# Seven pads of 64 to 96 bytes between the SBUF tensors of an attention and MLP kernel

## The edit

Seven unused tensors between the others.

Six of the pads are 16 floats a partition (64 bytes) and one is 24 (96 bytes). They are declared and never read or written. Names say what they stand below. No instruction, wait or order differs.

```diff
--- before.py
+++ after.py
@@ -271,11 +271,13 @@
         def both(name, shape, dt=F32):
             return top.enter_context(nc.sbuf_tensor(name, shape, dt))
 
+
         win_hi = both("win_hi", [P, KC, DF], F32R)
         with ExitStack() as raw:
 
             win_raw = raw.enter_context(nc.sbuf_tensor("win_raw", [P, KC, DF], F32))
         win_lo = both("win_lo", [P, KC, DF], F32R)
+        both("below_w_out", [P, 16])
         with ExitStack() as raw:
             wout_raw = raw.enter_context(nc.sbuf_tensor("wout_raw", [P, FT, DM], F32))
         wout_lo = both("wout_lo", [P, FT, DM], F32R)
@@ -285,6 +287,7 @@
         rt = [both("rt_early", [9 * EARLY, P]), both("rt_late", [9 * (PAIRS - EARLY), P])]
 
 
+        both("below_x", [P, 16])
         early = ExitStack()
 
         def sb0(name, shape, dt=F32):
@@ -311,6 +314,7 @@
             return one.enter_context(nc.sbuf_tensor(name, shape, dt))
 
         qk_a = sb1("qk_a", [P, 2, 2, S])
+        sb1("below_qk_b", [P, 16])
         qk_b = sb1("qk_b", [P, 2, 2, S])
         minus_s = sb1("minus_s", [P, max(RING) + 1, 2, SIDE])
         prob = sb1("prob", [P, 2, 4, S])
@@ -320,7 +324,9 @@
 
         sum_all = [sb1("sum_early", [P, 9, EARLY]), sum_late]
         rec_all = [sb1("rec_early", [P, 9, EARLY]), rec_late]
+        sb1("below_p_turned", [P, 24])
         pt = sb1("pt", [P, 2, NT, S])
+        sb1("below_v", [P, 16])
         v_st = sb1("v_st", [P, 2, NT, D])
         xt = sb1("xt", [P, 2, SIDE])
 
@@ -342,10 +348,12 @@
         t_hi = sb2("t_hi", [P, SEVEN, 3, HALF_M], F32R)
         m_sb = sb2("m_sb", [P, 2, CHUNKS * TB])
         s_sb = sb2("s_sb", [P, 2, 3, HALF_T])
+        sb2("below_gates", [P, 16])
         with ExitStack() as early_h:
             h_first = early_h.enter_context(nc.sbuf_tensor("h_first", [P, CHUNKS * TB], F32))
         gh = sb2("gh", [P, 2, 7, HALF_T], F32R)
         gl = sb2("gl", [P, 2, 7, HALF_T], F32R)
+        sb2("below_tables", [P, 16])
         with ExitStack() as early_sums:
             t_raw = early_sums.enter_context(nc.sbuf_tensor("t_raw", [P, SEVEN, 3, HALF_M], F32))
         t_lo = sb2("t_lo", [P, SEVEN, 3, HALF_M], F32R)
```

## The computation

```python
q_rot, k_rot = (rotate(q), rotate(k))
scores = scale * np.matmul(q_rot, k_rot.transpose(0, 1, 3, 2))
scores = scores - np.max(scores, axis=-1, keepdims=True)
attn = np.exp(scores)
attn = attn / (np.sum(attn, axis=-1, keepdims=True) + 1e-09)
x = np.matmul(attn, v)            # then heads side by side: x is 2304 x 512
h = x @ w_in                      # 512 x 2048
sp = np.where(h > 20.0, h, np.log1p(np.exp(np.minimum(h, 20.0))))
g = h * np.tanh(sp)
return (g @ w_out).astype(np.float32)   # 2048 x 512
```

## Where the time went without the edit

| what | before |
|---|---|
| time, median of 3 runs | 611.15 us |
| the profiled execution's own time | 611.58 us |
| its span | 609.4 us |
| granted TensorE clock over the span | 1.0 |
| PE busy (matmuls) | 602.1 us, 99% of the span |
| PEld busy (weight loads) | 528.6 us, 87% |
| DVE, ACT, POOL busy | 77%, 66%, 41% |
| PE on the chain that ended last | 90% |
| `hidden`, three lines, 576 matmuls each | 276 to 277 ns of one |
| `project` moving `wout`, three lines, 360 each | 280 to 281 ns of one |
| `project` moving `t`, three lines, 162 each | 283 ns of one |
| `p_times_v`, 640 matmuls of 288 columns | 411 ns of one |
| scores, 640 matmuls of 288 columns | 427 to 428 ns of one |

### One profiled run, no edit

How to read it: one execution, slowest core, us unless ns; L and a number is a source line. 1 busy time by engine, 2 the same in 40 slices (tenths; PEclk the granted TensorE clock), 3 DMA queues, 4 the chain that set the end, 5 groups by cost and what they waited for, 6 DMA issues and landing times.

```text
span 609.4 us, 15370 instructions
## 1 busy us (share of the span) xinstructions
PE 602.1 (99%) x6066; PEld 528.6 (87%) x6066; DVE 466.2 (77%) x804; ACT 402.1 (66%) x632; POOL 247.7 (41%) x242
## 2 busy tenths in 40 slices
PE   8999999999999999999999999999999999999997
PEld 5666666666666679999999999999999999999997
DVE  6878878878878888989758768678587686686785
ACT  5977878877878889756564654736547555646451
POOL 3998888998998456201302203105004022022000
PEclk9999999999999999999999999999999999999999
DMA  7587767767765740102102102111021021020000
GB/s 275 160 252 213 216 202 206 212 213 243 207 208 164 198 115 2 35 1 70 35 2 70 34 7 62 34 37 37 29 69 34 0 69 34 0 69 0 34 0 35
DMA packets 44960, 59.19 MB, mean 97 GB/s; under 512 B 4976, under 2 KB 32688, under 8 KB 44912
## 3 DMA queue, kind: packets, MB, share of 16 engines
q1 hardware_dynamic: 44912, 58.54, 32.5%
HBM read 42.60 MB, written 9.51 MB: 86 GB/s over the span
## 4 chain that ended last, share of the span: by engine, by line
PE 90%; DVE 4%; DMA 2%; ACT 2%; POOL 1%; issue 1%; ACTq 0%; SPq 0%; DVEq 0%; POOLq 0%
PE ps_s L801 14%; PE ps_s L727 12%; PE ps_h L881 10%; PE ps_h L882 10%; PE ps_h L883 10%; PE ps_y L895 9%; PE ps_y L894 9%; PE ps_y L896 9%; PE ps_t L769 7%; DMA start_t<-start_in 1%; PE ps_t L787 1%; DMA wout_raw<-qk_in 1%; DVE m_sb L1271 1%; DVE gl L1329 1%; DVE m_sb L1283 1%
## 5 line engine op out<-in xcount | busy, mean ns | idle before, releaser
L881 PE MATMUL ps_h<-xb_h,win_hi 128*128 128x256 f32 x576 | 159.4, 277 | 0.0
L883 PE MATMUL ps_h<-xb_h,win_lo 128*128 128x256 f32 x576 | 159.2, 276 | 0.0
L882 PE MATMUL ps_h<-xb_l,win_hi 128*128 128x256 f32 x576 | 159.2, 276 | 0.0
L651 POOL TENSOR_TENSOR x_raw<-x_raw,y_sb 128x256 f32<-128x256 f32 x36 | 35.5, 1015 | 227.3 <-DMA y_sb<-r_early 130.4
L1078 ACT ACTIVATE m_sb<-m_sb 128x1024 f32<-128x1024 f32 x35 | 37.1, 1061 | 137.4 <-DVE m_sb L1271 137.1
L1181 DVE TENSOR_SCALAR_CACHE_REDUCE minus_s<-ps_s 128x576 f32<-128x576 f32 x144 | 106.0, 753 | 26.3 <-PE ps_s L727 23.9
L881 PEld LDWEIGHTS ps_h<-xb_h,win_hi 128*128 128x128 f32 x576 | 108.2, 188 | 0.5 <-issue 0.4
L882 PEld LDWEIGHTS ps_h<-xb_l,win_hi 128*128 128x128 f32 x576 | 108.1, 188 | 0.0
L883 PEld LDWEIGHTS ps_h<-xb_h,win_lo 128*128 128x128 f32 x576 | 108.1, 188 | 0.0
L894 PE MATMUL ps_y<-wout_hi,gh 128*128 128x256 f32 x360 | 101.2, 281 | 0.7 <-DVE gl L1329 0.4
L895 PE MATMUL ps_y<-wout_lo,gh 128*128 128x256 f32 x360 | 101.3, 281 | 0.0
(11 more groups left out here) (107 smaller groups left out, 1270.5 us busy)
## 6 DMA issues: line engine op xcount, KB each, us to landing
raw_b<-qk_in SPq DMA_DIRECT2D x15, 576.0 KB, 4.5
start_t<-qk_in SPq DMA_DIRECT2D x14, 576.0 KB, 4.3
v_st<-v_in SPq DMA_DIRECT2D x32, 160.0 KB, 2.8
x_transposed<-xt SPq DMA_DIRECT2D x64, 72.0 KB, 2.5
x_raw<-x_transposed SPq DMA_DIRECT2D x9, 512.0 KB, 3.8
y_out<-y_sb SPq DMA_DIRECT2D x18, 256.0 KB, 2.1
qk_b<-qk_a SPq DMA_DIRECT2D x29, 144.0 KB, 2.4
win_raw<-w_in SPq DMA_DIRECT2D x16, 256.0 KB, 4.4
```

What stands on the lines that cost most here:

```text
L881: nc.tensor.matmul(o, wh, xb_h[:, k, :], start=(k == 0), stop=False)
L882: nc.tensor.matmul(o, wh, xb_l[:, k, :], start=False, stop=False)
L883: mm = nc.tensor.matmul(o, wl, xb_h[:, k, :], start=False, stop=(k == KC - 1))
```

## Expected

TensorE was taken to bound the kernel, with only read collisions to remove: 611.15 - 8.0 (projection) - 2.8 (times V) = 600.4 us, then 600.9 us as DVE may give a little back; range 598.5 to 606.0 us.

## On the chip

New time over old: 1.0081, so slower.

The changed kernel takes 616.24 us (median of 4 runs, 615.88 to 616.49) against 611.1 us before (4 runs): a ratio of 1.0081, with a 95% interval from 1.0064 to 1.0099. It is slower by 5.1 us. The profiled execution took 616.03 us, its span is 613.8 us against 609.4 us.

A forecast was written before the change was run, and what follows sets the result against it.

The forecast's parts named there:

- That TensorE sets the time there, at full clock: Where the change acts, TensorE bounds the kernel: PE 99% busy, 90% of the chain of waits, clock 1.0.
- The places of the tensors modulo 128: Start addresses before the change, assumed rounded up to 32 bytes: hidden weights 0, x 64; `wout_hi`, tables and gates 64.
- The pitch of matmuls follows these places: Hidden layer and projection: 256 columns cost 6.7 ns more where places agree, about two thirds of that in a mixture.
- Projection, 8.0 us to save: Projection: 1134 matmuls save 5.5 ns each, 6.2 us; 432 that move `wout` alone save 4.2 ns each, 1.8 us.
- Product with V, 2.8 us to save: Attention's times-V: 249 ns a pair against 240 ns for score pairs; 9 ns saved on each of 320 pairs.
- The hidden layer and the transposes ... should not change: Hidden layer and transposes: operands already 64 bytes apart modulo 128, so no change in time was expected.
- The strongest way to the other side: Something else sets the projection's pitch, nothing saved; 320 score pairs lose 6.7 ns each: 613.3 us; chance of slower 0.04.

## Review

### Why the prediction was wrong

The forecast was 600.9 us, with 598.5 to 606.0 us, and 0.87 for faster. The kernel took 616.24 us.

- **That TensorE sets the time there, at full clock:** right. PE is 99% busy and the granted clock 1.0 in both, and a change of pitch came through to the end whole.
- **The places of the tensors modulo 128:** they follow from the sizes and the rounding that the prediction assumed; no trace shows an address. With starts rounded up to 32 bytes the loaded and moved operands of the hidden layer are 64 bytes apart before and after, and those of the projection are together before (two in three where `wout` moves, all where tables move) and apart after.
- **"The pitch of matmuls follows these places":** this step, on which the whole saving rests, failed. It compared three kinds of stretches (113.3, 117.5 and 120.0 ns), found that their order agrees with how many operands share a place, and took it for a law. The traces show the same hidden operands at both 113.3 and 117.7 ns: in the trace of the kernel before the hidden quarter at 228 us ran at 117.7 ns and all after 265 us at 113.3; in that of the changed kernel the other way about; another execution with the same instructions and addresses up to 265 us ran the quarter at 228 us at 113.3 ns; and with one matmul of 64 columns put ahead of every quarter of the kernel before, no address changed, the hidden layer fell to 117.7 ns and the kernel took 621.71 us.
- **Projection, 8.0 us to save:** 0.9 us measured. With all loads and moves 64 bytes apart, it runs at 117.8 ns throughout, about the pitch of the slow rhythm, not at the 113.3 ns that the prediction gave it. The 118.7 ns stretches (with tables) gained 0.9 ns a matmul, the 117.8 ns ones (`wout` alone) nothing.
- **Product with V, 2.8 us to save:** nothing. Twenty matmuls take 2.65 us before and after, although `pt` and `v_st` went from one place to 64 bytes apart. The term was also misread. The 249 ns a pair came from dividing by nine a stretch whose first step is 294 ns; the eight others are 242 or 243 ns, the pace of the scores (242 ns a pair, in the prediction 240 by rounded rows). There was no difference to explain.
- **"The hidden layer and the transposes ... should not change":** this is the error that turned the sign, and **the main cause of the outcome**: the hidden layer went from 113.3 to 117.7 ns a matmul, 31 quarters of 48, 6.5 us, against 0.9 us gained in the projection and a measured loss of 5.1 us in all. It was not looked at whether a stretch depends on the one ahead of it. Before, the projection ended in steps of 120 or 121 ns behind tables, or 113 or 114 ns behind `wout` alone, and the hidden stretch that followed ran at 113.3 ns; in the changed kernel it ends in steps of 118 or 119 ns and the hidden stretch runs at 117.7 ns. With only the two pads beside the gates, which leave x and the hidden weights exactly where they were, the kernel took 617.64 us against 611.35 us, so the hidden layer slowed without a new address of its own. With one extra matmul in the whole of the kernel before two quarters are slow and, behind a table stretch that has settled at 120 ns, all others are fast again (611.97 us).
- **The strongest way to the other side** (the pitch is set by something else and nothing is saved, the scores lose by being moved apart, 613.3 us) had its first half right. The loss came in the layer that was called untouched, not in the scores.
- **The range** took the three pitches as exact prices of one mechanism. Even then the place explanation rested on one trace that could not tell cause from coincidence: nothing in it varied a place with the rest held still.

The Trainium skill, "TensorE: Matmul & The Clock Gate", section "Step-by-step: what each phase is for", says that loading the next tile's weights does not take read bandwidth from the running matmul. The hidden layer agrees so far as its places alone don't set its pitch (113.3 and 117.7 ns with the same operands), though no run here measures that bandwidth; but the pitch is no function of the column count alone, since the steps between equal 128x256 matmuls at clock 1.0 range from 112 to 122 ns in the steady projection of the kernel before.

The same page of the Trainium skill, section "LDWEIGHTS (loading the stationary operand)", gives about P / 1.2 ns for a load of P columns, 107 ns for 128 as an estimate by it. By this estimate the loads would be close to the measured pitch of 113 to 118 ns, and load and matmul nearly balanced. The trace's own records of the hidden layer's loads last 188 ns in the mean, one overlapping the next, so they don't bear the estimate out. No run here varies the number of loaded columns, so it is not shown that this balance makes the two rhythms.

What stays open: what exactly in the entry picks the rhythm, and what in the addresses sets the entry. No single step does: a last step of 114 ns was followed by quarters at 113.3 ns in the kernel before and at 117.7 ns with the pads beside the gates. That the entry picks it is shown by the extra matmul, and by the two executions that are alike up to the quarter at 228 us; that the pads act through the entry follows from equal hidden addresses with unequal pitch, and the chain between is not resolved. Nor was it varied by itself what the other engines read and write beside TensorE, which includes the tensors that the pads moved.

### What to carry to other kernels

A difference in pitch of 4 to 6% between two kinds of stretches in one trace is not a price list: check first whether the same instruction with the same operands shows both pitches somewhere, in the first block for instance, or behind a stop. Read a pitch from several steps in the middle of a group, not from its length divided by its count, since one slow first step hides in the mean. In a TensorE stream without waits, what stands ahead of a stretch can set its pitch, so compare every stretch before and after, also those that the change leaves alone, and re-measure after any change of addresses, however idle it looks. A small, steady slow stretch may be what holds the next, longer one in its fast rhythm; taking it away can cost more than it did.

### What the runs showed of the hardware

- The hidden layer's matmuls (128x256, one load each) have two rhythms at clock 1.0 that each last through a whole quarter of 48: 113, 113, 114 ns repeating (113.3 in the mean), and 117 to 119 ns (117.7 in the mean), 3.9% apart, with the same operands. Which one a stretch takes can differ between two executions of the same instructions (228 us).
- One matmul of 64 columns, with the one behind it 0.23 us, ahead of every quarter of the kernel before turns the 47 that follow from the first rhythm to the second (621.71 us against 611.35 us). In the changed kernel it turned one quarter, at 254 us, the other way.
- Starts of `pt` and `v_st` at one place or 64 bytes apart modulo 128 (worked out from the sizes, with starts rounded up to 32 bytes): no difference in 20 matmuls (2.65 us).
- A shift of 128 bytes of x and all operands of the projection left the pitch of the projection that moves tables at 118.7 ns and made three of four hidden quarters slow, 616.2 us against 611.55 us.
